# VectorE's order between the states and the first expert units: rests of x ahead of two weight splits, a rotation behind the first scaling, and ten unread products for six

## The edit

On VectorE's list, `low_x` and `pick_diagonal` of unit 2 come right behind the states and the two splits behind them. The rotation of unit 2 leaves the front and comes behind the scaling of the first slot, ahead of that of the second. On TensorE's list ten unread products stand ahead of the first slot where there were six.

```diff
@@ TensorE @@
             diagonal(AHEAD)
             pe.wait_ge(stated[1], stated_at(1, states_in(1)))
-            keep_clock(bank[4], 6)
+            keep_clock(bank[4], 10)
             for m in range(NTB):
                 for s in range(SLOTS1):
                     first(m, s)
@@ VectorE @@
             states(0)
             states(1)
-            split_low(2)
-            split_low(3)
             low_x(0)
             low_x(1)
             pick_diagonal(AHEAD, 0)
             pick_diagonal(AHEAD, 1)
-            rotate(AHEAD, 0)
+            split_low(2)
+            split_low(3)
             for m in range(NTB):
                 for s in range(SLOTS1):
                     scale(m, s)
                     if s:
                         hidden_low(m, s - 1)
+                    if m == 0 and s == 0:
+                        rotate(AHEAD, 0)
                     if s == SLOTS1 - 1:
                         hidden_low(m, s)
                     for u, step in units_at(m, s):
```

## The computation

```python
# q, k, v, alpha: (4, 8, 768, 48); 32 heads
for t in range(S):
    state = alpha[:, :, t, :, None] * state + np.einsum('bhd,bhe->bhde', k[:, :, t], v[:, :, t])
    y[:, :, t] = np.einsum('bhd,bhde->bhe', q[:, :, t], state)
x = y.transpose(0, 2, 1, 3).reshape(3072, 384)
p = domain_probs / (domain_probs.sum(-1, keepdims=True) + 1e-09)
for e in range(4):                       # w1[e]: 384 x 1024, w2[e]: 1024 x 384
    out += p[:, e:e + 1] * (np.maximum(x @ w1[e], 0.0) @ w2[e])
h = out @ w_in                           # 384 x 2048
result = (h - np.tanh(h)) @ w_out        # 2048 x 384
```

## Where the time went without the edit

| what | value |
|---|---|
| time, median of 3 runs | 1375.36 us (1374.29 to 1375.74) |
| span of the profiled execution | 1373.8 us |
| mean granted TensorE clock | 0.987 |
| TensorE busy | 1346.9 us, 98% |
| VectorE busy | 859.2 us, 63% |
| ScalarE busy | 569.1 us, 41% |
| GpSimd busy | 280.2 us, 20% |

### Profiler output for the unedited kernel

How to read it: one execution, slowest core, us unless ns; L and a number is a source line. 1 busy time by engine, 2 the same in 40 slices (tenths; PEclk the granted TensorE clock), 3 DMA queues, 4 the chain that set the end, 5 groups by cost and what they waited for, 6 DMA issues and landing times.

```text
span 1373.8 us, 26614 instructions
## 1 busy us (share of the span) xinstructions
PE 1346.9 (98%) x10589; PEld 1130.7 (82%) x10589; DVE 859.2 (63%) x1698; ACT 569.1 (41%) x1063; POOL 280.2 (20%) x270
## 2 busy tenths in 40 slices
PE   5899999999999999999999999999999999999999
PEld 5778788988878888878898888898887889888888
DVE  6874856985644975464787464497555478333385
ACT  1426256833233841414662323474231476111185
POOL 4767653014031002313001304000221000000000
PEclk7799999999999999999999999999999999999999
DMA  7497896866565656656655655655665465655552
GB/s 228 109 357 252 286 326 234 312 223 219 192 209 196 227 182 215 202 187 208 236 192 178 216 189 196 227 212 184 215 203 164 163 225 195 213 189 202 181 192 87
DMA packets 104682, 289.22 MB, mean 211 GB/s; under 512 B 9936, under 2 KB 64304, under 8 KB 104560
## 3 DMA queue, kind: packets, MB, share of 16 engines
q1 hardware_dynamic: 104128, 287.22, 62.3%
q10 hardware_dynamic: 432, 0.31, 0.1%
HBM read 242.61 MB, written 42.52 MB: 208 GB/s over the span
## 4 chain that ended last, share of the span: by engine, by line
PE 90%; DVE 6%; issue 2%; POOL 1%; DMA 1%; ACT 0%; DVEq 0%; SPq 0%; POOLq 0%; ACTq 0%
PE bank L742 15%; PE bank L743 13%; PE bank L744 13%; PE bank L767 9%; PE bank L768 9%; PE bank L769 9%; PE bank L793 4%; PE bank L791 4%; PE bank L792 4%; PE bank L633 3%; PE bank L691 1%; DVE RG L1265 1%; PE bank L611 1%; PE bank L663 1%; PE bank L653 1%
## 5 line engine op out<-in xcount | busy, mean ns | idle before, releaser
L967 ACT ACTIVATE HH<-GG 128x512 fp32r<-128x512 f32 x192 | 121.2, 631 | 630.5 <-PE bank L769 509.3
L742 PE MATMUL bank<-XB,RG 128*128 128x512 f32 x864 | 349.1, 404 | 3.5 <-DMA XB<-XS 3.1
L743 PE MATMUL bank<-XB,RG 128*128 128x512 f32 x864 | 340.0, 393 | 0.0
L744 PE MATMUL bank<-XB,RG 128*128 128x512 f32 x864 | 339.0, 392 | 0.0
L1215 DVE SCALAR_TENSOR_TENSOR GG<-bank,PB 128x512 f32<-128x512 f32 x192 | 133.4, 695 | 312.3 <-PE bank L744 312.0
L767 PE MATMUL bank<-HH,RG 128*128 128x512 f32 x576 | 224.3, 389 | 0.0
L768 PE MATMUL bank<-HH,RG 128*128 128x512 f32 x576 | 224.2, 389 | 0.0
L769 PE MATMUL bank<-HL,RG 128*128 128x512 f32 x576 | 224.0, 389 | 0.0
L1420 POOL TENSOR_TENSOR KU<-KU,TOT 128x256 f32<-128x256 f32 x80 | 62.2, 805 | 686.3 <-PE bank L633 686.3
L742 PEld LDWEIGHTS bank<-XB,RG 128*128 128x128 f32 x864 | 162.4, 188 | 44.4 <-issue 3.3
L744 PEld LDWEIGHTS bank<-XB,RG 128*128 128x128 f32 x864 | 162.5, 188 | 35.5
(11 more groups left out here) (121 smaller groups left out, 1687.6 us busy)
## 6 DMA issues: line engine op xcount, KB each, us to landing
RG<-scratch SPq DMA_DIRECT2D x240, 768.0 KB, 4.3
scratch<-RG SPq DMA_DIRECT2D x48, 768.0 KB, 5.3
VS<-vp SPq DMA_DIRECT2D x11, 768.0 KB, 6.1
WS<-w SPq DMA_DIRECT2D x32, 192.0 KB, 3.6
PB<-probs SPq DMA_DIRECT2D x6, 1024.0 KB, 6.9
AU<-qka SPq DMA_DIRECT2D x11, 512.0 KB, 5.4
R<-qka SPq DMA_DIRECT2D x11, 512.0 KB, 5.6
KU<-qka SPq DMA_DIRECT2D x11, 512.0 KB, 6.3
```

Of the source, the lines that this page charges most:

```text
L742: nc.tensor.matmul(out, w1(g, 0, kt), x_part(m, 0, kt), start=(kt == order[0]), stop=False)
L743: nc.tensor.matmul(out, w1(g, 0, kt), x_part(m, 1, kt), start=False, stop=False)
L744: last = nc.tensor.matmul(out, w1(g, 1, kt), x_part(m, 0, kt), start=False, stop=(kt == order[-1]))
L967: nc.scalar.activation(HH[:, h_slot(g)], GG[:, h_slot(g)], ACT.Copy).then_inc(high, 1)
```

## Forecast, written ahead of the run

The prediction took VectorE's own list up to slot 1's scaling as the bound. It added 0.1 to 1.0 us from VectorE and half a 1.5 us clock loss, giving about +0.9 us, 1376.2 us, range 1374.3 to 1378.3.

## On the chip

Run time stayed within half a per cent, up by 0.46%.

The changed kernel takes 1381.46 us (median, 1381.09 to 1381.8) against 1375.36 us: ratio 1.0046, 95% interval 1.0035 to 1.0057, about 6 us slower. The profiled executions differ by as much: 1379.8 us against 1373.8 us.

A forecast was written before the change was run, and what follows sets the result against it.

The forecast's parts named there:

- The limit: Up to slot 1's scaling, VectorE's own list bounds the stretch: 13.1 us of work behind 53.0, before and after.
- given back: At the picks before TensorE's next scores: they end at 71.9 to 72.8, not 71.8, so TensorE's earlier start gains nothing.
- rotation 4.5: In VectorE's list up to slot 1's scaling: unit 2's rotation takes 4.5 us, before and after the move.
- less contention: Strongest opposite case: the later rotation is less disturbed and the clock holds; scores 1.5 us sooner, kernel 1373.9 us.
- TensorE's start: In the front, after the states: the first move leaves at about 57.0 instead of 59.1, and TensorE begins near 60.0.
- The clock: Behind TensorE's idle time before the next scores: a drop costing about 1.5 us more, its chance about even.
- some 4 us: Before TensorE's next scores, while VectorE finishes the low part and six picks: the length of TensorE's idle time.
- about 1.5 us: Behind TensorE's idle time before the next scores: the cost of a clock drop, counted by half.
- 0.1 to 1.0 us: VectorE's share of the predicted slowdown, from the low part and picks ending at 71.9 to 72.8 instead of 71.8.

## Review

### Why the prediction was wrong

The prediction said 1376.2 us, +0.9, with a range up to 1378.3, and 86% for a change within 0.2%; the kernel takes 1381.46 us, 0.46% more. The main cause is the rotation's new place behind the first slot's scaling: there it runs beside GpSimd's weight splits of 2.1 us and waits for them, takes 7.8 us instead of 4.5, and leaves TensorE idle for 6.5 us, after which its clock is down. With the rotation alone put back in front the kernel takes 1374.93 us (ratio 0.999), and with the rotation alone moved, in the kernel before, 1382.72 us (ratio 1.0041): the move is needed for the loss and is enough for it.

- **The limit was named rightly.** The prediction said that VectorE's own list bounds this stretch, so an earlier start of TensorE is given back, and that the way leads through slot 1's scaling (VectorE's step on the result of that slot's first product) and six picks (masked copies of unit 2's scores out of PSUM) to TensorE's next scores (products of keys and queries). The chain of waits of the changed kernel runs just so.
- **The step that failed is the size of one term: "rotation 4.5", taken alike before and after, in the sum of VectorE's list up to slot 1's scaling.** It was taken from the old place, where GpSimd was making small tables (0.3 to 1.2 us each), and it held waits already: with GpSimd's splits held back and GpSimd idle for nearly all of it the rotation takes 3.2 us. In the new place GpSimd runs 128x768 splits, and single operations of the rotation take 2.19, 2.11 and 2.02 us, where three like them took 0.6, 0.69 and 0.42 us once the splits were held back. That is the 7.8 us, and it puts slot 1's scaling at 72.67 us, where the prediction had 68.3. The timeline of the kernel before already showed the splits starting at 65.8, in the stretch into which the rotation was moved; the prediction looked at GpSimd only for "less contention", the wrong sign.
- **It is a wait, not a shared rate, and not the DMA.** With GpSimd's splits held back until the rotation is done, the rotation takes 3.2 us in the same place and the kernel 1377.59 us (ratio 1.0009). With the rotation alone moved, its operations are long exactly while GpSimd works, and short (0.69, 0.42 us) once it stops, at a DMA share of 1.02. That it is a wait shows in the lengths: a 128x512 operation of 0.69 us took 2.11 and a 128x256 one of 0.42 took 2.02, so they grow by a like amount and not in proportion. The kernel before showed it as well, in VectorE's 192 low parts (the rest of a slot's scaled result, two inputs in SBUF): the 44 that begin while a GpSimd instruction runs take 0.68 to 2.12 us, and every one of them ends 0.54 to 0.57 us after that instruction; the 147 that meet none take 0.68 to 0.69 us. The Trainium skill states the rule in "SBUF — State Buffer", section "Who interferes with whom": a VectorE instruction with two inputs in SBUF contends with a GpSimd instruction that reads SBUF, one with at most one SBUF input does not outside the two-port modes, and the shared pair of ports is an exclusive lock; of the two-port modes it says that whoever issues first has the pair for the whole instruction and the other blocks. The traces agree: rotation and low part (two SBUF inputs) stretch to about one split each, while of the 56 scalings that begin while a GpSimd instruction runs in the kernel before, their first input in PSUM, 53 take 0.68 to 0.69 us and three about 0.9.
- **TensorE's start was somewhat too early.** Predicted near 60.0, it is at 61.7: in this execution the outputs of the front came about 0.9 us later (ScalarE's first copy of x starts at 55.19 us, not 54.31; why, no run shows), and the ten unread products (2.43 us) ended at 61.9. No part of the loss hangs on it: with the rotation put back in front TensorE starts at 61.63 too.
- **The clock was weighted at one half and came in full.** The idle time was put at "some 4 us" and was 6.5; the drop was priced at about 1.5 us and cost 2.2. Behind it the granted clock is 0.50 and the way from the late scores to the next takes 9.4 us instead of 7.3. With the idle time filled by unread products that way falls back to 7.2 us and the kernel to 1378.7 us (ratio 1.0018).
- **The sum, by the traces:** 3.9 us for the late picks (slot 1's scaling 4.5 us late, less 0.6 us as the low part behind it met no split: 0.68 us, not 1.23), and 2.2 us for the clock: 6.1 us, beside 6.0 between the two spans. The prediction's own sum does not come out as written: the middle of its "0.1 to 1.0 us" and half of 1.5 make about 1.3, not 0.9. Both lie in its range, and the miss does not hang on it.
- **The early rests, the products and the high clock in the first two slots bought next to nothing.** With all of them and the rotation in front, the kernel takes 1374.93 us, the scores start at 72.20 against 71.96, and the gain is at most 0.2%. There GpSimd's own list, later by 2 us (its splits start at 67.86, not 65.80), holds the scores after these, which wait for its keys until 79.69 (79.22 before).

### What to carry to other kernels

Before moving a VectorE operation with two inputs in SBUF (or an fp32 copy within SBUF), look at what GpSimd runs at the new time: a chain of short ones beside a queue of long GpSimd instructions can wait out one of these for each of its own. Price a moved instruction by a row from the neighbourhood it moves into, not from the one it leaves; here the low parts of the kernel before stood in that neighbourhood. And an idle time of TensorE has two prices, the wait itself and the clock behind it, to be read apart.

### What the runs showed of the hardware

The first operation of the rotation, a copy with one input in SBUF, is held as well when it starts during a split: 1.90 us with the rotation alone moved, instead of 0.42.

GpSimd's splits are longer too beside such operations: held back behind the rotation, the four took 8.11 us beside VectorE's low parts, singly 1.83 to 2.30; in the changed kernel the last one, beside picks and a scaling, took 1.81. The two long ones among the four (2.26 and 2.30) begin while a low part runs, the two short ones (1.83) while none does.

An idle time of about 3 us took the clock in one kernel and not in another: 3.1 us in the kernel before was followed by a stretch at 0.50, and so was 3.19 us with the rotation alone moved (0.50 from 62.5 to 65.5), but 3.19 us with GpSimd's splits held back was followed by none, as its window shows (length, busy time of PE, PEld, DVE, ACT and POOL, granted clock, DMA). What decides between them no run here tells.

```profile
73.00:77.00 4.00, 4.00 (x46) 3.34 (x47) 4.00 (x9) 0.63 (x1) 4.00 (x3) 1.00 1.02 423
```
